# Late attention stages with 32-column weights in bursts, and a raw-weight ring of three

## The diff under test

The products of couple, solve and state each become products with 32 columns of weights, one for each 32-partition quadrant of the output. The stages y and xT become one, yT, which yields the transposed output directly; its feature order is other than before, and the rows of `moe_w_in` are permuted on the host. All stages behind the inverse go in ten groups of up to three stages, one group in each of the MLP steps 21 to 30, put as one burst between the step's two products. `u_sb` becomes a buffer of its own (32 heads x 64 floats a partition, cleared once), and the resid stage writes into it; `r_sb` goes, and `RAW_RING` is 3 instead of 4.

```diff
-RAW_RING, SPLIT_RING = 4, 4
+RAW_RING, SPLIT_RING = 3, 4
...
+LATE = 21
+def make_groups():
+    groups = [[] for _ in range(2 * B + 2)]
+    for n in range(2 * B):
+        groups[max(0, (n - 1) // 2 if n < 4 else n - 3)].append(("couple", n))
+    for b in range(B):
+        groups[b + 1].append(("solve", b))
+        groups[b + 5].append(("yT", b))
+        groups[b + 6].append(("state", b))
+    for n in range(B + SUBS - 2):
+        groups[n + 2].append(("sweep", n))
+    order = ("state", "yT", "sweep", "solve", "couple")
+    return [sorted(group, key=lambda x: order.index(x[0])) for group in groups]
...
-        at[20 + n * 105 // (10 * len(late))].append(x)
+    for n, group in enumerate(GROUPS):
+        at[LATE + n] += group
...
-        u_sb = lanes[:, 0:HEADS * D].rearrange("p (h e) -> p h e", e=D)
-        r_sb = sb("r_sb", [P, HEADS, D])
+        u_sb = sb("u_sb", [P, HEADS, HALF])
...
                 if stage == "couple":
                     for a in range(4):
-                        last = nc.tensor.matmul(ps[0:P - SUB, a * P + SUB:(a + 1) * P], gq[:, 4 * i + a, 0, 0:P - SUB],
-                                                tinv_t[:, 4 * i + a, SUB:], start=True, stop=True)
-                        yield
+                        for quad in range(SUBS - 1):
+                            rows = slice(SUB * quad, SUB * quad + SUB)
+                            last = nc.tensor.matmul(ps[rows, a * P + SUB:(a + 1) * P], gq[:, 4 * i + a, 0, rows],
+                                                    tinv_t[:, 4 * i + a, SUB:], start=True, stop=True)
                 if stage == "solve":
                     for a in range(H):
-                        last = nc.tensor.matmul(ps[:, a * D:(a + n) * D], tinv_t[:, h, :],
-                                                r_sb[:, h:h + n, :].rearrange("p h e -> p (h e)"), start=True, stop=True)
-                        yield
+                        for quad in range(SUBS):
+                            rows = slice(SUB * quad, SUB * quad + SUB)
+                            last = nc.tensor.matmul(ps[rows, a * D:(a + 1) * D], tinv_t[:, h, rows], u_sb[:, h, 0:D],
+                                                    start=True, stop=True)
...
+                if stage == "yT":
+                    for c in range(DC):
+                        cols = slice(c * P, (c + 1) * P)
+                        for operand in range(2 if c < DC - 1 else 3):
+                            for quad in range(SUBS):
+                                out = ps[SUB * quad:SUB * quad + SUB, cols]
...
+                                rhs = kq_t[:, p, 1, :] if operand == 0 else gq[:, h, 1, :]
+                                last = nc.tensor.matmul(out, lhs, rhs, start=operand == 0,
+                                                        stop=operand == (1 if c < DC - 1 else 2))
                 if stage == "state":
                     for a in range(PAIRS_B):
-                        last = nc.tensor.matmul(ps[0:HALF + D, a * 2 * D:(a + 1) * 2 * D],
...
+                        for quad in range(SUBS):
+                            rows = slice(SUB * quad, SUB * quad + SUB)
+                            last = nc.tensor.matmul(ps[rows, a * 2 * D:(a + 1) * 2 * D], keys[:, rows],
+                                                    u_sb[:, 2 * p:2 * p + 2, 0:D], start=True, stop=True)
...
-                if stage == "xT":
-                    for c in range(DC):
-                        last = nc.tensor.transpose(ps[:, c * P:(c + 1) * P], y_sb[:, i, c * P:(c + 1) * P], ident[:])
-                        yield
+                if (stage, i) in GROUP_ENDS:
+                    yield
```

More of the change, by code:

```diff
@@ L32 @@
 CREDIT = 1
-CONSTS_POOL, CONSTS_DVE = 9, 4
+CONSTS_POOL, CONSTS_DVE = 9, 5
 BANKS = 3
@@ L54, in sweeps_of @@
     return [(r, n + 1 - r) for r in range(1, SUBS) if 0 <= n + 1 - r < B]
+LATE = 21
[11 more added lines that the diff above has]
+    return [sorted(group, key=lambda x: order.index(x[0])) for group in groups]
+GROUPS = make_groups()
+GROUP_ENDS = [group[-1] for group in GROUPS]
 def make_schedule():
@@ L97 @@
 STAGES = [x for s in range(STEPS) for x in SCHEDULE[s]]
-EMPTIED_BY = {"kT": "act", "gram": "dve", "resid": "dve", "couple": "act", "solve": "act", "y": "act",
-              "state": "dve", "xT": "dve", "sweep": "dve"}
+EMPTIED_BY = {"kT": "act", "gram": "dve", "resid": "dve", "couple": "act", "solve": "act", "yT": "dve",
+              "state": "dve", "sweep": "dve"}
 SLOTS = [x for x in STAGES if x[0] in EMPTIED_BY]
@@ L106, with products @@
 PRODUCTS = {"sourc": 0, "clear": 0, "lanes": 0, "place": 0, "colum": 0, "inver": 0, "kT": 4, "gram": 0.5,
-            "resid": PAIRS_B, "coupl": 4, "solve": H, "sweep": 1, "y": 3 * PAIRS_B, "state": PAIRS_B, "xT": DC}
+            "resid": PAIRS_B}
+def products(stage, i):
+    return PRODUCTS.get(stage[:5], int((stage, i) in GROUP_ENDS))
 def products_of(stages):
-    return int(sum(PRODUCTS[stage[:5]] for stage, _ in stages))
+    return int(sum(products(*x) for x in stages))
 FILLERS = {("gram", 0): 2, ("couple", 0): 11}
@@ L122, in halves @@
     stages = SCHEDULE[s]
+    if s >= LATE:
+        return stages, []
     if s == FC - 1:
         return stages[:RESID_BEFORE + 1], stages[-1:]
-    products = [PRODUCTS[stage[:5]] for stage, _ in stages]
-    if sum(products) and s not in FRONT:
-        n = sum(sum(products[:n + 1]) <= sum(products) / 2 for n in range(len(products)))
+    counts = [products(*x) for x in stages]
+    if sum(counts) and s not in FRONT:
+        n = sum(sum(counts[:n + 1]) <= sum(counts) / 2 for n in range(len(counts)))
     else:
@@ L131, in halves, with feature_rows @@
     return stages[:n], stages[n:]
+def feature_rows():
+    rows = []
+    for c in range(DC - 1):
+        for quad in range(SUBS):
+            h = SUBS * c + quad
+            rows += [h * D + h % 2 * (D - SUB) + n for n in range(SUB)]
+    for p in range(PAIRS_B):
+        rows += [2 * p * D + SUB + n for n in range(D - SUB)] + [(2 * p + 1) * D + n for n in range(D - SUB)]
+    return rows
 def g_buffer(s):
@@ L168, in delta_rule_and_two_mlps @@
         inv_src = lanes[:, 0:1024].rearrange("p (t h) -> p t h", h=HEADS)
-        u_sb = lanes[:, 0:HEADS * D].rearrange("p (h e) -> p h e", e=D)
         inv_lane = sb("inv_lane", [P, SUB, SUB])
         ident_lane = sb("ident_lane", [P, SUB, SUB])
-        r_sb = sb("r_sb", [P, HEADS, D])
+        u_sb = sb("u_sb", [P, HEADS, HALF])
+        u_pair = u_sb[:].rearrange("p (a h) e -> p a (h e)", h=2)
         state = sb("state", [P, PAIRS, 2 * D])
-        y_sb = r_sb[:].rearrange("p (b h) e -> p b (h e)", b=B)
         beta_sb = sb("beta_sb", [P, HEADS])
@@ L439, in attention @@
                     ps = filled(act, "solve", i, it)
-                    nc.scalar.copy(u_sb[:, i * H:(i + 1) * H, :],
+                    nc.scalar.copy(u_sb[:, i * H:(i + 1) * H, 0:D],
                                    ps[:, 0:HD].rearrange("p (h e) -> p h e", e=D)).then_inc(slot_read_act, 1)
-                if stage == "y":
-                    ps = filled(act, "y", i, it)
-                    nc.scalar.copy(y_sb[:, i, :], ps[:, 0:HD]).then_inc(slot_read_act, 1)
-                if stage == "xT":
-                    ps = filled(act, "xT", i, it)
+                if stage == "yT":
+                    ps = filled(act, "yT", i, it)
                     if not isinstance(it, int):
@@ L508, in _ @@
             nc.vector.memset(zero[:], 0.0).then_inc(consts_dve, 1)
+            nc.vector.memset(u_sb[:], 0.0).then_inc(consts_dve, 1)
             count, part_done = [0], [0, 0]
@@ L600, in attention @@
                     dve.wait_ge(v_in, it * 16 + 16)
-                    nc.vector.tensor_tensor(r_sb[:, heads, :], v_sb[:, heads, :],
+                    nc.vector.tensor_tensor(u_sb[:, heads, 0:D], v_sb[:, heads, :],
                                             ps[:, 0:HD].rearrange("p (h e) -> p h e", e=D),
@@ L608, in attention @@
                         rows, own = slice(SUB * r, SUB * r + SUB), slice(b * H, (b + 1) * H)
-                        last = nc.vector.tensor_tensor(u_sb[rows, own, :], u_sb[rows, own, :],
+                        last = nc.vector.tensor_tensor(u_sb[rows, own, 0:D], u_sb[rows, own, 0:D],
                                                        ps[rows, 0:HD].rearrange("p (h e) -> p h e", e=D), ALU.subtract)
@@ L618, in attention @@
                     last.then_inc(slot_read_dve, 1)
-                if stage == "xT":
-                    ps = filled(dve, "xT", i, it)
+                if stage == "yT":
+                    ps = filled(dve, "yT", i, it)
                     dve.wait_ge(xhi_ready, it * B + i + 1)
@@ L722, in attention @@
                 source = {"resid": [], "couple": [], "kT": [], "gram": [("kT", i // 4)], "solve": [("resid", i)],
-                          "sweep": [("solve", i)] * (i < B) + [("sweep", i - 1)] * (i > 0),
```

(63 more changed lines are left out.)

## The computation

```python
k_n = k / (np.linalg.norm(k, axis=-1, keepdims=True) + 1e-06)
for t in range(S):
    y[:, :, t] = np.einsum('bhd,bhde->bhe', q[:, :, t], state)
    v_old = np.einsum('bhde,bhd->bhe', state, kt)
    state = state + bt[:, :, :, None] * np.einsum('bhd,bhe->bhde', kt, vt - v_old)
x = y.transpose(0, 2, 1, 3).reshape(B * S, H * D)
h = x @ moe_w_in;  x = np.where(h > 0, h, np.exp(np.minimum(h, 0)) - 1) @ moe_w_out
h = x @ moe2_w_in; out = (h / (1 + np.exp(-1.702 * h))) @ moe2_w_out
```

## Where the time went without the edit

| | |
|---|---|
| median of 3 runs (lowest, highest) | 1210.52 us (1199.71, 1212.69) |
| profiled execution, time and span | 1204.16 us, 1202.4 us |
| PE busy, PEld busy | 1127.4 us (94%), 923.3 us (77%) |
| DVE, ACT, POOL busy | 684.9 us (57%), 448.7 us (37%), 114.0 us (9%) |
| mean granted TensorE clock | 0.975 |
| chain that ended last | PE 81%, DVE 10%, issue 4%, ACT 3%, DMA 1% |

### Its profile

One profiled execution on the slowest core, in us unless ns is written; L12 is line 12 of the kernel. 1 busy time (PEld: TensorE's weight loads), 2 busy tenths in 40 slices (PEclk: granted clock), 3 DMA queues, 4 the chain that ended last, 5 costly groups with the idle time before them and its releaser, 6 DMA issues.

```text
span 1202.4 us, 19180 instructions
## 1 busy us (share of the span) xinstructions
PE 1127.4 (94%) x6940; PEld 923.3 (77%) x6940; DVE 684.9 (57%) x1559; ACT 448.7 (37%) x674; POOL 114.0 (9%) x56
## 2 busy tenths in 40 slices
PE   5379988899999999999999989999999999999998
PEld 4278666788878788768878867878877878888887
DVE  5654589733569734367853367863366862344433
ACT  2322545533344432335342225442235452233422
POOL 5012243342000010000000000001000000000000
PEclk9589999999999999999999999999999999999999
DMA  5003666654866533656543476553375653367673
GB/s 158 1 1 85 230 199 219 205 181 132 238 184 193 162 94 105 135 196 185 170 132 97 112 218 169 158 168 99 103 211 158 184 149 104 104 172 210 182 203 114
DMA packets 79551, 183.97 MB, mean 153 GB/s; under 512 B 9056, under 2 KB 26464, under 8 KB 79456
## 3 DMA queue, kind: packets, MB, share of 16 engines
q1 hardware_dynamic: 79456, 182.68, 52.9%
HBM read 152.76 MB, written 29.88 MB: 152 GB/s over the span
## 4 chain that ended last, share of the span: by engine, by line
PE 81%; DVE 10%; issue 4%; ACT 3%; DMA 1%; POOL 0%; DVEq 0%; SPq 0%; ACTq 0%
PE h_ps L834 30%; PE y_ps L850 29%; PE slot L711 4%; PE slot L765 3%; PE slot L755 3%; PE slot L786 3%; PE slot L775 2%; DVE lanes L576 2%; DVE inv_lane L582 2%; PE slot L783 2%; PE slot L744 1%; PE slot L795 1%; DVE gq L542 1%; ACT tinv_t L431 1%; DVE g_sb L641 1%
## 5 line engine op out<-in xcount | busy, mean ns | idle before, releaser
L834 PE MATMUL h_ps<-x_hi,w_hl 128*128 128x512 f32 x1152 | 395.6, 419 | 15.4 <-POOL w_hl L383 12.1
L850 PE MATMUL y_ps<-g_hi,w_hl 128*128 128x512 f32 x1152 | 398.9, 414 | 0.0
L834 PEld LDWEIGHTS h_ps<-x_hi,w_hl 128*128 128x128 f32 x1152 | 208.3, 191 | 61.5 <-POOL w_hl L383 15.7
L850 PEld LDWEIGHTS y_ps<-g_hi,w_hl 128*128 128x128 f32 x1152 | 214.2, 190 | 39.5 <-issue 5.0
L850 PE MATMUL y_ps<-g_lo,w_hl 128*128 128x512 f32 x576 | 237.1, 412 | 0.0
L834 PE MATMUL h_ps<-x_lo,w_hl 128*128 128x512 f32 x576 | 235.4, 415 | 0.0
L475 ACT CAST g_hi<-g_sb 128x512 fp32r<-128x512 f32 x192 | 119.1, 620 | 277.0 <-DVE g_sb L641 169.1
L655 DVE TENSOR_TENSOR g_lo<-g_sb,g_hi 128x512 fp32r<-128x512 f32 x192 | 137.3, 715 | 85.2 <-ACT g_hi L475 84.7
L646 DVE TENSOR_TENSOR g_sb<-h_ps,e_sb 128x512 f32<-128x512 f32 x96 | 66.3, 690 | 146.5 <-ACT e_sb L470 146.2
L834 PEld LDWEIGHTS h_ps<-x_lo,w_hl 128*128 128x128 f32 x576 | 109.8, 191 | 18.9
L850 PEld LDWEIGHTS y_ps<-g_lo,w_hl 128*128 128x128 f32 x576 | 109.1, 189 | 18.6
(11 more groups left out here) (68 smaller groups left out, 1118.5 us busy)
## 6 DMA issues: line engine op xcount, KB each, us to landing
w_hl<-w_parts SPq DMA_DIRECT2D x320, 384.0 KB, 3.2
w_parts<-w_hl SPq DMA_DIRECT2D x32, 768.0 KB, 4.4
w_raw<-w_in SPq DMA_DIRECT2D x32, 192.0 KB, 4.4
w_raw<-w_out SPq DMA_DIRECT2D x32, 192.0 KB, 4.2
k_sb<-k_tok SPq DMA_DIRECT2D x6, 768.0 KB, 5.9
kq_t<-q_t SPq DMA_DIRECT2D x12, 384.0 KB, 7.2
v_sb<-v_tok SPq DMA_DIRECT2D x6, 768.0 KB, 8.0
y_out<-out_sb SPq DMA_DIRECT2D x18, 256.0 KB, 3.3
```

What stands on the lines that cost most here:

```text
L834: last = nc.tensor.matmul(h_ps[s % 2][:], w_hl[:, 0, ring, w, c * P:(c + 1) * P], x[:, m, c, :], start=(c, n) == order[0], stop=(c, n) == ...
L850: last = nc.tensor.matmul(y_ps[c][:], w_hl[:, 1, ring, w, cols], g[:, g_buffer(s), :], start=f == 0 and n == 0, stop=f == FC - 1 and n == 2)
```

## Timing with the edit

The kernel needs nearly the same time, 0.43% more.

The changed kernel takes 1209.01 us, the median of 20 runs, against 1205.16 us of 20 runs of the kernel before (the 1210.5 us that the prediction started from was the median of the first three of these). The ratio is 1.0043, 95% interval 1.0022 to 1.0064: slower by about 5 us, which lies within 2% and so counts as the same. Two runs of the changed kernel fell in a slower state (1269.57 and 1551.48 us) and are left out of the ratio.

A forecast was written before the change was run, and what follows sets the result against it. TensorE (94% busy) was to set the pace in the steady blocks, the three-buffer weight loop in block 0. Sum: 1210.5 + 53 + 4 - 40 - 5 = about 1223 us, range 1194 to 1250.

The forecast's parts named there:

- The loss: Block 0, raw-weight ring cut to three: no load is ahead any more; +53 us for turns, perhaps 4 us more on TensorE.
- longer turns: Block 0's weight ring: 29 turns of about 8.2 us instead of 6.4, 238 us instead of 185, +53 us.
- a lower TensorE clock: Block 0: TensorE idles in every step and products behind a gap run slower, perhaps 4 us more.
- said to win nothing in block 0: Block 0: the +53 us of longer turns swallows all that the block would gain.
- The rival named there: Block 0: landing mostly queueing, shorter at the slower pace; 7 us turns cost only 18 us, kernel near 1184 us.
- The first chain: First chain, without MLP work: the cheaper late stages give perhaps 5 us.
- The gain: Blocks 1 to 4: late stages fall from 37 us to 25 to 27, 10 us less beside each, 40 us.
- The estimate of the stages after the change: A block's late stages: sweeps 5 us, solve 4, couple 6, state 3, yT about 7; 25 to 27 us.
- The start of the sum: Whole kernel before the change: 1210.5 us, to which losses were added and from which gains were taken.

## Review

### Why the prediction was right in its mechanism and wrong in its sum

The kernel is about 5 us slower (1209.0 against 1205.2) because the ring of raw weights has three buffers instead of four: that costs block 0 56.4 us, and the cheaper late stages win back 52 elsewhere. The load for a step leaves SyncE's queue behind the store of the step before, which waits for that step's split; with three buffers that load is the one needed next, and so no load is ever ahead. Each turn of block 0 then strings together low split 1.81 us, issues 1.22, landing 4.21 and high cast 0.84, 8.18 us in all with the gaps between, while the MLP's own 18 products take 4.1. Block 0 grew from 202.1 to 258.5 us. Put into the kernel before by itself, the ring of three cost 57 us (1260.99 against 1204.03); with the ring kept at three and the load merely issued ahead of the store, the changed kernel took 1146.05 us, 5% faster than the kernel before. By the order of the queue each load then leaves behind the split two steps before its own, as it did with four buffers.

The step that failed is the size of the gain in the steady blocks: 40 us were put against the loss, and 46.8 came, in a sum whose two large terms nearly cancel.

**The loss.** The prediction put it at 53 us for longer turns and 4 us for a lower TensorE clock: 57 against the 56.4 by which block 0 grew. The loop and its parts were right, since every part stood in rows of before and none changed at the slower pace. That the two figures meet is partly luck: the turns took 8.5 us on average instead of 8.2 and added 60.5 us, and the late stages, which were said to win nothing in block 0, won some 6 there (with the ring of three alone in the kernel before, block 0 grew by 62.8 us). The granted clock did fall in block 0 (mean 0.91 from 113 to 360 us, 0.97 over block 0 before), but TensorE has slack in most of its steps and is not in the turn; no run separated its share.

**The rival named there**, that the landing is mostly queueing and shrinks to give 7 us turns and 1184 us, did not happen: in the turns of the chain the landing is 4.21 us, and with the load issued ahead of the store its median is still 4.3.

**The first chain**, the attention of block 0 that runs alone. 5 us were expected, 5.3 came; but the same chain took 114.9 us in the kernel before and 117.3 with only the ring cut, so that a single profile has it to some 2 us.

**The gain, the term that was mis-sized.** 10 us beside each of blocks 1 to 4, 40 in all, were expected; 46.8 came, and 13.1 to 13.4 in blocks 1 and 4, which the stalls of the last section spare. In block 4 the twelve steps from 20 on took 82.6 us before and 69.3 after. Twelve steps of bare MLP take 49.0, so the late stages cost 33.6 us before and 20.3 after; 37 and 25 to 27 were predicted (scaled strictly by columns from a sweep of 0.88 us, the parts come to 27.6). Both were too high, by some 3 and 6 us, so that part of the error cancelled. The estimate of the stages after the change was too high because it added them one by one, each with its tail. In a burst a stage's quadrants start while those of the last one drain. By the starts in the first chain, where the stages stand in the same order, a solve takes 0.68 us until the next stage starts where the estimate had 1, a sweep 0.53 where it had 0.88, and a yT 1.57 where it had 1.8: over four, six and four of them 4 us less.

**The start of the sum.** It began at 1210.5 us, the median of three runs that reach from 1199.7 to 1212.7; twenty give 1205.2. With the measured terms it closes: 1205.2 + 56.4 - 46.8 - 5.3 = 1209.5 us, against 1209.0. The prediction of 1223 us was thus 14 us too high, 5 of it in the start and 7 in the gain, and what remained of two large terms of opposite sign, some 4 us, was less than half of the 12 us forecast.

**Which part of the change gains.** Not narrow weights as such. With the load ahead of the store and the solve alone back on 128 columns of weights, the kernel was 23.4 us slower (1169.42 against 1146.05), some 4.8 us a block. A wide record of solve took 0.11 us, and y's six records, four of them of only 48 columns, took as much each (0.68 us together), so it seems that the wide weights set their pace, and that the quadrants hide it; no run separated that. With couple and state back on wide weights their steps did not change by more than 0.2 us: a quadrant there streams the same 96 columns as the wide product did. The rest of the 13 us a block can be estimated from rows, though no run took it apart: y and the transposes, 108 wide records at 0.11 us or 12 us, against four yT at 1.57 or 6; and six sweeps, each of which pushed two MLP products 1.0 us further apart before and takes 0.53 in a burst, 3 us. And the bursts are not an ornament: with the same narrow products spread over up to 12 places of a step the kernel took 1303 us, because each place between full-width products costs some 0.33 us beyond its share of a burst. Wide products spread in that way cost no more than in a row, 0.11 us a record, so it is the narrow ones that need the bursts. The Trainium skill, "TensorEngine Tiling (Array Packing)", Key Properties, says that changing the tiling mode drains TensorE, and gives no price. The trace agrees: a narrow set starts 0.43 us behind the wide product ahead of it, about when that product's 0.49 us end.

### What to carry to other kernels

When a ring loses a buffer, write out for each load which event it leaves behind, and add up the loop from that event back to itself; if the loop is longer than a step, the step takes the loop's length. Before paying for the buffer, look at the order of the issuing queue: here the load stood behind a store that waited for the very split that the load should have run ahead of. And where a forecast is the difference of two large terms, size both equally well, for what is left of them hangs on their errors.

### What the runs showed of the hardware that was not expected

TensorE stood still for some us in the first steps of blocks 2 and 3, the second and third turn of the hardware loop, with "issue" as the reason: no semaphore, no busy engine that the profile shows. Before the change such a gap was 1.5 and 1.2 us long, in the changed kernel 3.7 in both blocks. In the kernel after:

```profile
546.24 0.48 PE L880 MATMUL y_ps<-g_lo,w_hl 128*128 128x512 f32 x1
550.38 0.18 PEld L766 LDWEIGHTS slot<-ident,kn 128*128 128x128 f32 x1 [3.98 <-issue]
550.39 0.47 PE L766 MATMUL slot<-ident,kn 128*128 128x128 f32 x1 [3.66 <-issue]
```

The products behind the gap run at half pace for a while (0.64 us from one wide product to the next with a transpose between, 0.34 ahead of the gap): the granted clock is 0.50, the level of 1.2 GHz, from 550.4 to 555 us, and 1.00, the level of 2.4, from 540 to 546. The first three steps of blocks 2 and 3 took 27.3 and 26.4 us in the kernel after, 24.5 and 23.5 before, and 19.6 in block 4 of both: in these profiles the change paid some 6 us of its gain here. With the load issued ahead of the store they took 27.2 and 26.8 us, and with couple and state also on wide weights 19.6 and 19.9; four runs of that kernel lay within 0.8 us, of the other within 9. Instruction DMA packets (queue q8) go with it in part: 62 before, 86 after, 75 with couple and state wide; but 77, with the solve alone wide, went with 27.0 us in both blocks. And the kernel before with only the ring cut, whose code is as long as before, took 20.3 and 19.6 us, so the number of instructions does not settle it. The cause stays open: whether the loop's jump back or the traffic beside it holds up the instructions was not tried.
